# Attention scores of the last 24 steps: three fp32r products per head over 256 columns, with the split into parts on GpSimd

## What was changed

For steps 32 to 55 GpSimd copies queries and keys into a rounded high part (`qk_hi`) and subtracts it to get a low part (`qk_lo`), one iteration ahead of the scores. TensorE computes the scores of a head as high by high, high by low and low by high, over 256 columns, of which the last 12 are zeros. Raw queries and keys use two slots in place of four from step 32 on; the other two hold the low parts. From step 28 on two of the four probability slots are used, and the other two hold the high parts. The next raw slot is filled once the split has read it.

```diff
+PARTS_FROM = STEPS + PAIRS
+PARTS_AT = {at - 1: s for s, at in SCORE_AT.items() if s >= PARTS_FROM}
-    qk, att_at, _ = place("qk", [P, QK_SLOTS, QK], fp32)
+    qk, att_at, _ = place("qk", [P, QK_SLOTS, QKW], fp32)      # QKW = QT + 256
+    qk_lo, _, _ = place("qk_lo", [P, 2, QKW], f32r, att_at + 4 * 2 * QKW)
+    qk_hi, _, _ = place("qk_hi", [P, 2, 2 * KP], f32r, prob_at + 4 * 2 * 2 * KP)
@@ sync: queries_keys, next_inputs
-            if s >= FIRST + QK_SLOTS:
+            if s >= PARTS_FROM + 2:
+                sp.wait_ge(qk_lo_ready, s - PARTS_FROM - 1)
+            elif s >= FIRST + QK_SLOTS:
                 sp.wait_ge(s_ready, s - QK_SLOTS + 1)
...
-            if s + QK_SLOTS < NS:
+            if s + QK_SLOTS < PARTS_FROM + 2:
                 queries_keys(s + QK_SLOTS)
+            if PARTS_FROM <= s < NS - 2:
+                queries_keys(s + 2)
@@ gpsimd
+        def query_parts(s):
+            pool.wait_ge(qk_in[qk_slot(s)], qk_landed(s))
+            if s - PARTS_FROM < 2:
+                pool.wait_ge(pt_psum, STEPS)
+            else:
+                pool.wait_ge(s_ready, s - 1)
+            if s == PARTS_FROM:
+                pool.wait_ge(s_ready, s)
+            nc.gpsimd.tensor_copy(qk_hi[:, s % 2, 0:QKW], qk[:, s % 2, :]).then_inc(qk_hi_ready, 1)
+            pool.wait_ge(qk_hi_ready, s - PARTS_FROM + 1)
+            nc.gpsimd.tensor_tensor(qk_lo[:, s % 2, :], qk[:, s % 2, :], qk_hi[:, s % 2, 0:QKW], ALU.subtract).then_inc(qk_lo_ready, 1)
...
         for i in range(NI):
+            if i in PARTS_AT:
+                query_parts(PARTS_AT[i])
             denominator(i)
             if i >= 1:
                 g_low(i - 1)
@@ tensor: scores
+            if in_parts(s):
+                pe.wait_ge(qk_lo_ready, s - PARTS_FROM + 1)
+                hi, lo = qk_hi[:, s % 2], qk_lo[:, s % 2]
+                for j, (q, k) in enumerate(((hi, hi), (hi, lo), (lo, hi))):
+                    for h in range(2):
+                        p = slice(h * D, (h + 1) * D)
+                        last = mm(dst[0:QT, h, 0:KP], q[p, 0:QT], k[p, QT:QKW], j == 0, j == 2)
+                last.then_inc(s_ready, 1)
+                return
             for h in range(2):
                 p = slice(h * D, (h + 1) * D)
                 last = mm(dst[0:QT, h, 0:n], slot[p, 0:QT], slot[p, QT:QT + n], True, True)
@@ vector: row_max
-            if s >= PROBS:
+            if s >= STEPS + 2:
+                dve.wait_ge(pt_psum, s - 1)
+            elif s >= PROBS:
                 dve.wait_ge(pt_psum, s - PROBS + 1)
```

More of the change, by code:

```diff
@@ L26 @@
 QK = QT + KC
+QKW = QT + KP
 QK_SLOTS = 4
@@ L126, in program @@
     g_lo, _, g_end = place("g_lo", [P, 2, GT], f32r)
-    qk_spare, _, at = place("qk_spare", [P, QK_SPARE, QK], fp32, g_at)
+    qk_spare, _, at = place("qk_spare", [P, QK_SPARE, QKW], fp32, g_at)
     assert at <= g_end
@@ L176, in program @@
     masks, _, _ = place("masks", [QT, 3, KC], bf16)
-    qk, att_at, _ = place("qk", [P, QK_SLOTS, QK], fp32)
+    qk, att_at, _ = place("qk", [P, QK_SLOTS, QKW], fp32)
     vs, _, _ = place("vs", [P, V_SLOTS, 2 * P], fp32)
-    prob, _, _ = place("prob", [P, PROBS, 2, KP], fp32)
+    prob, prob_at, _ = place("prob", [P, PROBS, 2, KP], fp32)
     prob_t, _, att_end = place("prob_t", [P, 2, 4, QT], fp32)
+    qk_lo, _, _ = place("qk_lo", [P, 2, QKW], f32r, att_at + 4 * 2 * QKW)
+    qk_hi, _, _ = place("qk_hi", [P, 2, 2 * KP], f32r, prob_at + 4 * 2 * 2 * KP)
     h_inv, h_at, _ = place("h_inv", [P, 2, GT], fp32)
@@ L280, in qk_slot @@
     def qk_slot(s):
+        if in_parts(s):
+            return s % 2
         return s % (QK_SLOTS + QK_SPARE) if early(s) else s % QK_SLOTS
@@ L286, in qk_of, with in_parts, prob_slot @@
         return qk[:, k] if k < QK_SLOTS else qk_spare[:, k - QK_SLOTS]
+    def in_parts(s):
+        return s >= PARTS_FROM
+    def prob_slot(s):
+        return s % PROBS if s < STEPS else s % 2
     def qk_landed(s):
-        return 16 * (s // (QK_SLOTS + QK_SPARE) + 1 if early(s) else FIRST // (QK_SLOTS + QK_SPARE) + (s - FIRST) // QK_SLOTS + 1)
+        return 16 * sum(qk_slot(u) == qk_slot(s) for u in range(s + 1))
     def slot_of(c):
@@ L347, in program @@
     split_lo = sem("split_lo")
+    qk_pads = sem("qk_pads")
+    qk_hi_ready = sem("qk_hi_ready")
+    qk_lo_ready = sem("qk_lo_ready")
     s_ready = sem("s_ready")
@@ L697, in _ @@
         pool.wait_ge(coef_ready, 3)
+        pool.wait_ge(qk_pads, 1)
         for i in range(NI):
+            if i in PARTS_AT:
+                query_parts(PARTS_AT[i])
             denominator(i)
@@ L815, in turn @@
                     c = slice(k * P, (k + 1) * P) if w == KC - P else slice(k * P, k * P + w)
-                    last = nc.tensor.transpose(dst[0:c.stop - c.start, j * QT:(j + 1) * QT], prob[0:QT, s % PROBS, h, c],
+                    last = nc.tensor.transpose(dst[0:c.stop - c.start, j * QT:(j + 1) * QT], prob[0:QT, prob_slot(s), h, c],
                                                ident[0:QT, 0:QT])
@@ L1130, in exponent @@
             for h in range(2):
-                last = nc.scalar.activation(prob[0:QT, s % PROBS, h, 0:n], prob[0:QT, s % PROBS, h, 0:n], ACT.Exp,
+                last = nc.scalar.activation(prob[0:QT, prob_slot(s), h, 0:n], prob[0:QT, prob_slot(s), h, 0:n], ACT.Exp,
                                             bias=neg_max[0:QT, s % PROBS, h:h + 1], scale=-1.0,
@@ L1329, in _ @@
             v.memset(prob[:, m, :, KC:KP], 0.0)
+        v.memset(qk[:, :, QK:QKW], 0.0).then_inc(qk_pads, 1)
         chain = [0]
@@ L1352, in row_max @@
             for h in range(2):
-                last = v.tensor_tensor_reduce(prob[0:QT, s % PROBS, h, 0:n], score_bank(s)[0:QT, h, 0:n], masks[:, m, 0:n],
+                last = v.tensor_tensor_reduce(prob[0:QT, prob_slot(s), h, 0:n], score_bank(s)[0:QT, h, 0:n], masks[:, m, 0:n],
                                               -float(D) ** -0.5, LARGEST, ALU.add, ALU.min,
@@ L1370, in normalize @@
             n = keys(s)
-            tt(prob[0:QT, m, :, 0:n], prob[0:QT, m, :, 0:n],
+            tt(prob[0:QT, prob_slot(s), :, 0:n], prob[0:QT, prob_slot(s), :, 0:n],
                row_inv[0:QT, m].unsqueeze(2).broadcast_to([QT, 2, n]), ALU.mult).then_inc(p_ready, 1)
```

## The program it belongs to

```python
# attention: B, H, S, D = 2, 8, 768, 64
scores = np.matmul(q, k.transpose(0, 1, 3, 2)) / np.sqrt(D)
scores = np.where(is_sink | in_window, scores, -1e9)      # 4 sinks, window of 128
a = softmax(scores)
x = np.matmul(a, v)                                       # -> 1536 x 512
# network: 512 -> 2048 -> 512
h = x @ w_in
P = a[0] + a[1] * h + a[2] * h**2 + a[3] * h**3
Q = 1 + abs(b[0]) * abs(h) + abs(b[1]) * h**2
x2 = (P / (Q + 1e-6)) @ w_out
# experts: each token to the first of the largest logits, capacity 384
e = argmax(x2 @ w_gate); g = softmax(x2 @ w_gate)[e]
out = g * (np.maximum(x2 @ w1[e], 0) @ w2[e])
```

## The kernel as it stood

| | before |
|---|---|
| median of 3 runs | 446.9 us |
| profiled execution: its time, its span | 447.17 us, 445.4 us |
| TensorE busy (PE) | 430.7 us, 97% |
| VectorE busy (DVE) | 353.7 us, 79% |
| ScalarE busy (ACT) | 284.1 us, 64% |
| GpSimd busy (POOL) | 263.6 us, 59% |
| share of TensorE in the chain that ended last | 85% |
| granted TensorE clock, mean | 0.995 |

### Profiler output for the unedited kernel

One profiled execution on the slowest core, in us unless ns is written; L12 is line 12 of the kernel. 1 busy time (PEld: TensorE's weight loads), 2 busy tenths in 40 slices (PEclk: granted clock), 3 DMA queues, 4 the chain that ended last, 5 costly groups with the idle time before them and its releaser, 6 DMA issues.

```text
span 445.4 us, 8515 instructions
## 1 busy us (share of the span) xinstructions
PE 430.7 (97%) x2730; PEld 347.8 (78%) x2731; DVE 353.7 (79%) x1012; ACT 284.1 (64%) x723; POOL 263.6 (59%) x297
## 2 busy tenths in 40 slices
PE   8998799999999999999999999999999999999994
PEld 7676678778887777777878777877788898979973
DVE  2997888898778978899977878999877699872454
ACT  4775777677676766776677675756577567763300
POOL 6995676776787543555444454543678866558301
PEclk9999899999999999999999999999999999999999
DMA  7987233593112222111211211100064200004001
GB/s 214 299 273 211 59 99 104 164 294 88 40 46 56 101 58 57 58 34 53 59 56 63 94 30 30 52 1 1 1 212 147 68 1 24 1 11 133 0 25 49
DMA packets 30077, 37.52 MB, mean 84 GB/s; under 512 B 3536, under 2 KB 21968, under 8 KB 30032
## 3 DMA queue, kind: packets, MB, share of 16 engines
q1 hardware_dynamic: 29552, 35.39, 26.5%
q0 software_dynamic: 480, 1.57, 1.1%
HBM read 29.87 MB, written 7.08 MB: 83 GB/s over the span
## 4 chain that ended last, share of the span: by engine, by line
PE 85%; DVE 9%; issue 3%; ACT 1%; POOL 1%; POOLq 0%; DVEq 0%
PE y L775 31%; PE sc_odd L775 30%; PE sc_even L775 11%; PE turned L775 6%; PE turned L816 5%; PE sc_even L883 1%; DVE h_num L1407 1%; DVE h_num L1417 1%; DVE prob L1354 1%; DVE sc_odd L1401 1%; DVE h_den L1398 1%; DVE h_num L1415 1%; PE y L816 1%; DVE prob L1371 1%; ACT h_num L1193 0%
## 5 line engine op out<-in xcount | busy, mean ns | idle before, releaser
L657 POOL TENSOR_SCALAR h_den<-h_inv,coef 128x384 f32<-128x384 f32 x64 | 48.9, 764 | 134.9 <-ACT h_inv L1186 134.6
L775 PE MATMUL sc_odd<-x_hi,w_hi 128*128 128x384 f32 x256 | 91.1, 356 | 1.7 <-DVE x_lo L1387 1.3
L775 PE MATMUL sc_odd<-x_hi,w_lo 128*128 128x384 f32 x256 | 86.9, 339 | 0.0
L775 PE MATMUL sc_odd<-x_lo,w_hi 128*128 128x384 f32 x256 | 86.6, 338 | 0.0
L775 PE MATMUL y<-w_hi,g_hi 128*128 128x512 f32 x192 | 80.2, 418 | 0.9 <-POOL g_lo L665 0.9
L775 PE MATMUL y<-w_lo,g_hi 128*128 128x512 f32 x192 | 75.4, 393 | 0.0
L775 PE MATMUL y<-w_hi,g_lo 128*128 128x512 f32 x192 | 75.3, 392 | 0.0
L660 POOL TENSOR_TENSOR h_den<-h_den,h_inv 128x384 f32<-128x384 f32 x64 | 68.1, 1065 | 5.3
L665 POOL TENSOR_TENSOR g_lo<-h_num,g_hi 128x384 fp32r<-128x384 f32 x64 | 65.2, 1019 | 3.2 <-ACT g_hi L1203 3.2
L1175 ACT ACTIVATE h_inv<-h_den,coef 128x384 f32<-128x384 f32 x64 | 39.5, 617 | 42.2 <-POOL h_den L660 41.8
L1131 ACT ACTIVATE prob<-prob,neg_max 112x244 f32<-112x244 f32 (+1 forms) x112 | 53.2, 479 | 16.3 <-DVE neg_max L1354 16.3
(11 more groups left out here) (234 smaller groups left out, 839.9 us busy)
## 6 DMA issues: line engine op xcount, KB each, us to landing
qk<-ah SPq DMA_DIRECT2D x40, 178.0 KB, 2.4
stage<-wh SPq DMA_DIRECT2D x24, 256.0 KB, 3.6
vs<-ah SPq DMA_DIRECT2D x48, 128.0 KB, 2.9
sw<-w SPq DMA_DIRECT2D x16, 256.0 KB, 3.0
result<-zeros SPq DMA_DIRECT2D x1, 3072.0 KB, 12.4
x_dram<-x2s SPq DMA_DIRECT2D x12, 256.0 KB, 2.4
spare<-wh SPq DMA_DIRECT2D x8, 256.0 KB, 4.1
qk_spare<-ah SPq DMA_DIRECT2D x8, 178.0 KB, 4.1
```

The costliest lines, as they stand in the source:

```text
L657: nc.gpsimd.tensor_scalar(h_den[:, s], u, coef[:, AB + 1:AB + 2], coef[:, AB:AB + 1], ALU.mult, ALU.add).then_inc(lin_ready, 1)
L775: return nc.tensor.matmul(dst, lhsT, rhs, start=start, stop=stop)
```

## Forecast, written ahead of the run

TensorE was taken to bound the stretch of steps 32 to 55. Shorter scores were to save 4.1 us, less 0.6 us allowed for slowed VectorE and late denominators, giving 443.4 us, between 441.5 and 450.0.

## Timing with the edit

About level: a run takes 0.39% more time than it did.

The kernel with the change took 448.18 us (median of 20 runs, 445.91 to 450.23), the one before in the same sessions 446.37 us (20 runs, 444.35 to 447.84): a ratio of 1.0039, 95% interval 1.002 to 1.0057. The change makes the kernel slower by 0.4%; by the ratio that is some 1.7 us. The profiled span is 447.5 us.

A forecast was written before the change was run, and what follows sets the result against it.

The forecast's parts named there:

- shorter scores: TensorE, steps 32 to 55: cheaper score steps save 4.1 us in all, nearly all of it reaching the end.
- 0.6 us for engines that disturb each other: Allowance of 0.6 us for VectorE slowed by its neighbour and for denominators that start late now and then.
- GpSimd's work counts only if it makes TensorE wait: Between 200 and 240 us TensorE is busy 40.00 of 40.00 us, so GpSimd's new work costs only through TensorE waits.
- 1.4 us of work into a gap of 2.65 us ahead of the denominator: GpSimd, each step: a copy of about 0.44 us and a subtraction of 0.97 lie in a 2.65 us gap.
- the three products save 0.17 us a step: TensorE score step: 0.75 us in place of 0.92, saving 0.17 on each of 24 steps.
- three times 0.11 for the pairs of products: TensorE score step: 256-column products of the two heads overlap, so three times 0.11 make 0.33 us.
- 0.10 to drain: End of a TensorE score step: about 0.10 us to drain, taken as 0.32 less 0.22.
- The named way to the other side: TensorE scores: heads' products do not overlap, 0.76 us in place of 0.60, 3.9 us more, 450.8 us; chance of slower 0.24.
- the halved slots cost nothing: Probability slots, halved from step 28 on, wait for a transpose of an iteration before and should cost nothing.

## Afterwards

### Why the prediction was wrong

The prediction took 4.1 us for shorter scores off the 446.9 us of before and added 0.6 us for engines that disturb each other: a gain of 3.5 us, to 443.4. The kernel became slower, by a ratio of 1.0039 or some 1.7 us. Both terms were mis-sized: from step 32 to step 55 in the traces, the shorter scores gave 1.2 us and the disturbance cost 2.9. Neither error alone would have turned the sign (4.1 less 2.9 is still a gain, and so is 1.2 less 0.6).

**Main cause.** GpSimd's split of queries and keys runs at the moment at which VectorE does the routing of the tokens, and short VectorE instructions of it stand still until GpSimd's instruction ends: one took 1.00 us in place of 0.23. VectorE's row maximum and its taking of the routing's products come late, and TensorE, which shares those PSUM banks, waits. With the split alone, and fp32 scores as before, the kernel took 449.71 us, a ratio to the kernel before of 1.0063 (1.0036 to 1.0091), and the stretch from step 32 to step 55 grew from 158.13 to 161.07 us. With the change but no split from step 34 on, it took 446.08 us, 0.9983 (0.9963 to 1.0003). With the whole computation and the split merely started after the row maximum, it took 446.09 us, 0.9976 (0.9954 to 0.9998); the ratio of the change is 1.0039.

**That GpSimd's work counts only if it makes TensorE wait** was the right rule, and it was checked on the wrong path. The prediction put 1.4 us of work into a gap of 2.65 us ahead of the denominator. It does fit there: the split took 0.50 and 1.00 us on average, GpSimd still waited 1.11 us for the next denominator's input in the iteration at 209 us, and TensorE's products wait for GpSimd's low part `g_lo` for 0.9 us in all, before and after. But the gap on GpSimd was not idle time for VectorE. The 0.6 us allowed for a slowed VectorE and late denominators is the first step that failed: the split alone costs 2.9 us, more than the products give.

**It is not spread over 24 steps.** Four iterations carry it: they became 0.79, 0.80, 0.37 and 0.97 us longer, 2.93 together, and all others together 0.97 shorter. In those four VectorE's routing stands between the split and a wait of TensorE. With only the 12 splits behind routing work left out the kernel took 445.88 us, 0.9979 (0.9959 to 0.9998), as with all left out from step 34 on. A mean busy share shows none of this: VectorE went from 34.83 to 35.70 us of 40 between 200 and 240 us.

**That the three products save 0.17 us a step** was of the right sign and mis-sized; it is the second step that failed, and it missed by 2.9 us, the 0.6 us by 2.3. A step takes 0.53 to 0.55 us from its first weight load to that of the transposes, where it took 0.60: 0.05 to 0.07 saved, and with the split left out from step 34 on 1.16 us over the stretch from step 32 to step 55, not 4.1. The prediction had 0.43: three times 0.11 for the pairs of products, which overlap, and 0.10 to drain. In step 42 the three loads follow each other by 0.09 and 0.12 us, close to the 0.11 worked out. But from the last of them to the load of the transposes pass 0.32 us; less 0.11 for the columns that leaves 0.21 for the drain, not 0.10: on 24 steps 2.6 of the 2.9 us. The 0.10 had been read from another passage, that from the last down product into the scores.

**The named way to the other side, products of the two heads that do not overlap,** did not happen: six products at 0.11 us one after another would be 0.66 us, more than the whole 0.53. The time ended on the other side for a reason that the prediction had as a small allowance. That 448.2 us lies within the stated range, 441.5 to 450.0, is luck: its upper side was there for products that do not overlap.

**That the halved slots cost nothing** held: they stayed in the kernel with the split left out from step 34 on, and there TensorE's weight loads waited for VectorE 2.6 us between 198 and 310 us, where it was 2.3 before the change and 5.5 with it.

**How one instruction is held** can be read in the trace of the change. `oh_col`, an instruction of the routing (72 columns, both inputs in SBUF), took 1.00 us in place of 0.23 and ended 0.08 us after the subtraction that ran beside it. Two iterations later `r_rest`, also with both inputs in SBUF, took 0.82 us on three columns, where it had been 0.16; it started at 213.26 and ended at 214.08. GpSimd's timeline of the change has the subtraction from 213.08 to 214.06:

```profile
213.08 0.98 POOL L703 TENSOR_TENSOR qk_lo<-qk,qk_hi 128x368 fp32r<-128x368 f32 x1
```

and VectorE's timeline has `r_rest` between two casts; the first of these started 0.03 us before the subtraction, the second after its end, so that they do not show whether a cast is held:

```profile
213.05 0.17 DVE L1551 CAST r_g<-r_rest 128x3 bf16<-128x3 f32 x1
213.26 0.82 DVE L1552 TENSOR_TENSOR r_rest<-r_rest,r_g 128x3 f32<-128x3 f32 x1
214.12 0.17 DVE L1553 CAST r_g<-r_rest 128x3 bf16<-128x3 f32 x1
```

That a cast can be held, though it has one input, shows in the trace of before, where one of three columns took 0.72 us, the two behind it 0.17 each; it ended 0.03 us after GpSimd's `g_lo` (GpSimd's line, then VectorE's):

```profile
210.63 1.00 POOL L665 TENSOR_TENSOR g_lo<-h_num,g_hi 128x384 fp32r<-128x384 f32 x1
...
210.94 0.72 DVE L1495 CAST r_g<-r_gate 128x3 bf16<-128x3 f32 x1
```

So holds of this length stood in the trace before the prediction was made. In the same trace `r_tm`, 24 columns with both inputs in SBUF, took 0.87 us, where `r_tmp`, of the same size and with GpSimd idle beside it, took 0.18 at 174.35 us; `r_tm` ended at 181.11 us and `g_lo` at 181.07:

```profile
180.07 1.00 POOL L665 TENSOR_TENSOR g_lo<-h_num,g_hi 128x384 fp32r<-128x384 f32 x1
...
180.24 0.87 DVE L1459 TENSOR_TENSOR r_tm<-r_oh,E_col 128x24 f32<-128x24 f32 x1
```

VectorE's long instructions of the activation that have one input in PSUM keep their durations (the two that follow the row maximum have means of 610 and 562 ns between 140 and 320 us, before and after); one that started at 207.88 us, beside a subtraction that ran from 207.46 to 208.44, took its usual 0.61 us.

The Trainium skill says this of two inputs in "SBUF — State Buffer", section "Who interferes with whom": a VectorE instruction with two SBUF inputs contends with a GpSimd instruction that reads SBUF, and the lock is exclusive: whichever comes first keeps the other out for its whole length. The traces agree, in both directions as far as they show it: `oh_col` and `r_rest` ended 0.08 and 0.02 us after the subtraction beside them, and the subtraction took 1.17 us when it started beside `oh_slot`, and 0.98 when it did not. No run here varied the kind of operand, so that condition is read from the rows and the page, while the effect of the split's place is measured.

What stays open is small: whether the change with the split moved behind the row maximum is a gain over the kernel before. From step 32 to step 55 it takes 157.17 us in the trace, 0.96 less than before, but the interval of its ratio reaches 0.9998.

### What to carry to other kernels

Read both engines' rows of the same microseconds, and of the iteration with the most side work, not of a typical one. If a helper's work must stay, move its start behind the sensitive instructions with a wait; here that brought the ratio from 1.0039 to 0.9976. And size a short product by the rows from its first load to the next operation's first load: of 0.53 us here, three times the pitch of the pairs, 0.12 us, explains 0.36.
